# Channel norms of batch 2 from channel-major rows, its q.k products in three split passes, an earlier first matmul and a last store in two parts

## What was changed

Batch 2's norms no longer come from the blocks. The host passes its q and k a second time, transposed, as `qk_t`; ScalarE squares 32 pieces of 128x752 and sums each along its row, two in each group of tiles 1 and 2. `acc1`, its adds, the squares of `late` and of the pairs, and the second `channel_sums` are gone. Each pair is now split by ScalarE and VectorE into fp32r parts, and each of its fp32 products becomes three fp32r matmuls. There are 13 late blocks and 17 pairs; one late block is multiplied in group 0. TensorE's first matmuls wait for `zeros` only, and are five and not six; VectorE's work on alpha and tau comes after the adds of batch 1; `acc0` is folded on VectorE before its sums. The last store becomes one per 128 channels, the first of them behind its own copy.

```diff
-    PIECES = [2] + [4] * 11 + [1]
+    PIECES = [2, 3] + [4] * 10 + [2]
-    LATE = 11
+    LATE = 13
-            def channel_sums(b):
...
-                    for half in range(2):
-                        sums = nc.tensor.matmul(sums_ps[:, n:n + 1], acc[:, half, n * P:(n + 1) * P],
-                                                ones[:, 0:1], start=half == 0, stop=half == 1)
+            def pair_blocks(n):
+                pe.wait_ge(pair_lo_ready, n + 1)
+                for i in range(2):
+                    for kc in range(CC):
+                        ks = slice(C + kc * P, C + (kc + 1) * P)
+                        for k_part, q_part in ((pair_hi, pair_hi), (pair_hi, pair_lo), (pair_lo, pair_hi)):
+                            product = nc.tensor.matmul(
+                                S[:, kc * C:(kc + 1) * C], k_part[:, i, ks], q_part[:, i, 0:C], start=False,
+                                stop=n == PAIRS - 1 and i == 1 and k_part is pair_lo, skip_group_check=True)
+                product.then_inc(qk1_summed, 1)
+            def channel_sums():
+                pe.wait_ge(const_ready, 3)
+                pe.wait_ge(acc0_folded, 1)
                 for n in range(2 * CC):
+                    sums = nc.tensor.matmul(sums_ps[:, n:n + 1], acc0[:, 0, n * P:(n + 1) * P], ones[:, 0:1],
+                                            start=True, stop=True)
-            pe.wait_ge(const_ready, 5)
-            keep_warm(6)
+            pe.wait_ge(zeros_ready, 1)
+            keep_warm(5)
-            late_blocks(8, LATE)
+            late_blocks(8, LATE - 1)
                 if G > 0:
                     down(G - 1, 2)
+                else:
+                    late_blocks(LATE - 1, LATE)
-                if G == SUMS_G:
-                    pe.wait_ge(c11_done, G + 1)
-                    channel_sums(1)
+            def square_rows(n):
+                act.wait_ge(rows_loaded[n % SQ_RING], 16 * (n // SQ_RING + 1))
+                nc.scalar.activation(rows_t[:, n % SQ_RING, :], rows_t[:, n % SQ_RING, :], ACT.Square,
+                                     accum_out=sq_part[:, n // PARTS, n % PARTS:n % PARTS + 1]
+                                     ).then_inc(sq1_ready, 1)
+            def split_pair_hi(n):
+                act.wait_ge(pair_loaded, 16 * (n + 1))
...
+                nc.scalar.copy(pair_hi[:, :, :], pair[:, :, :]).then_inc(pair_hi_ready, 1)
-            square_late(*LATE_SUBS[0])
-            square_late(*LATE_SUBS[1])
+                if G in PAIR_AT:
+                    split_pair_hi(PAIR_AT[G])          # before the copy of v's part and take_x(G, 1, 3)
+                for n in SQ_AT.get(G, ()):
+                    square_rows(n)                     # after take_x(G, 1, 3), before take_x(G, 2, 1)
+            def split_pair_lo(n):
+                dve.wait_ge(pair_hi_ready, n + 1)
+                nc.vector.tensor_tensor(pair_lo[:, :, :], pair[:, :, :], pair_hi[:, :, :].bitcast(fp32),
+                                        ALU.subtract).then_inc(pair_lo_ready, 1)
-            add_late(*LATE_SUBS[0])
-            add_late(*LATE_SUBS[1])
+                if G in PAIR_AT:
+                    split_pair_lo(PAIR_AT[G])          # in the first half of the group; the old add was at its end
-            store(ALL - 1, 1)
+            for oc in range(CC):
+                sp.wait_ge(y_copied, 2 * CC * (ALL - 1) + CC + oc + 1)
+                sp.dma_start(y_v[:, oc, n0:n0 + H], y_stage[:, 1, oc, 0:H]).then_inc(y_stored[1], 16)
```

More of the change, by code:

```diff
@@ L52, in build @@
     RING = 7
-    LATE = 11
-    LATE_PARTS = (4, 4, 3)
+    LATE = 13
+    LATE_PARTS = (4, 4, 5)
     PAIRS = (NBLK - LATE) // 2
     assert LATE + 2 * PAIRS == NBLK
-    PAIR_RING = 2
     SUBS = [(i, n, min(2, PIECES[i] - n)) for i in range(len(PIECES)) for n in range(0, PIECES[i], 2)]
     PAIR_TILES = (1, 2, 3)
+    PARTS = 8
+    PART = N // PARTS
+    SQ_RING = 2
+    SQ_TILES = (1, 2)
     SOFT_TILE = 4
@@ L91, in build @@
         v_stage = sb("v_stage", [P, 4, HALF])
-        pair = sb("pair", [P, PAIR_RING, 2, ROW])
-        acc1 = sb("acc1", [P, 2, ROW])
+        sq_part = sb("sq_part", [P, 2 * CC, PARTS])
+        with ExitStack() as first:
+            mf1 = first.enter_context(nc.sbuf_tensor("mf1", [P, NOP + 1, P], fp32))
+        rows_t = sb("rows_t", [P, SQ_RING, PART])
         at = sb("at", [P, CC, C])
-        mf0 = sb("mf0", [P, NOP + 1, P])
+        with ExitStack() as between:
+            scratch = between.enter_context(nc.sbuf_tensor("scratch", [P, 4, ROW], fp32))
+            mf0 = between.enter_context(nc.sbuf_tensor("mf0", [P, NOP + 1, P], fp32))
+        pair = sb("pair", [P, 2, ROW])
+        pair_hi = sb("pair_hi", [P, 2, ROW], fp32r)
+        pair_lo = sb("pair_lo", [P, 2, ROW], fp32r)
         w_hi = sb("w_hi", [P, FJ, C], fp32r)
@@ L123, in build @@
         v_hi, v_lo = (v_hi0, v_hi1), (v_lo0, v_lo1)
-        w_slice = pair[:, :, :, :].rearrange("p a b n -> p (a b n)").rearrange(
+        alpha_sb, tau_sb = small_sb[:, 0:FJ], small_sb[:, FJ:FJ + 1]
+        w_slice = scratch[:, :, :].rearrange("p a n -> p (a n)").rearrange(
             "p (s c f) -> p s c f", s=SLICES, c=CC)
@@ L127, in build @@
             "p t (j n) -> p t j n", j=4)
-        scores, probs = pair[:, 0, 0, :], pair[:, 0, 1, :]
+        scores, probs = scratch[:, 0, :], scratch[:, 1, :]
         scores = scores.rearrange("p (c d) -> p c d", c=CC)
         probs = probs.rearrange("p (c d) -> p c d", c=CC)
-        rq_row = pair[:, 1, 0, 0:C]
-        rq_diag = pair[:, 1, 1, 0:C].rearrange("p (c d) -> p c d", c=CC)
+        rq_row = scratch[:, 2, 0:C]
+        rq_diag = scratch[:, 3, 0:C].rearrange("p (c d) -> p c d", c=CC)
         sum_sq, root, r_root, quot, twice, norm, inv = (col[:, n, :] for n in range(7))
@@ L151, in build @@
         late_loaded = [sem(f"late_loaded{n}") for n in range(len(LATE_PARTS))]
-        pair_loaded = [sem(f"pair_loaded{n}") for n in range(PAIR_RING)]
+        pair_loaded = sem("pair_loaded")
+        rows_loaded = [sem(f"rows_loaded{n}") for n in range(SQ_RING)]
         slice_loaded = [sem(f"slice_loaded{n}") for n in range(SLICES)]
@@ L210, in build @@
         SUMS_G, ROOT_G, BROADCAST_G, SCALE_G, EXP_G, MOVE_G = (SOFT + n for n in range(6))
-        LATE_SUBS = [(n, min(2, LATE - n)) for n in range(0, LATE, 2)]
-        LATE_STEPS = (3, LATE - 1)
-        LATE_AT = {0: LATE_SUBS[2:4], 1: LATE_SUBS[4:5], 2: LATE_SUBS[5:6]}
+        LATE_STEPS = (LATE - 1,)
+        SQ_AT = {}
+        for n in range(2 * CC * PARTS):
+            SQ_AT.setdefault(SQ_TILES[0] * JP + n // 2, []).append(n)
+        assert max(SQ_AT) < (SQ_TILES[-1] + 1) * JP
         W_AT = {G: (2 * G + 2, 2 * G + 3) for G in range(1, JP - 1)}
@@ L239, in load_pair, with load_rows @@
                 n0 = LATE + 2 * n
[L240 to L243, removed]
+                if n > 0:
+                    sp.wait_ge(pair_lo_ready, n)
+                sp.dma_start(pair[:, :, :].rearrange("p n c -> p (n c)"),
+                             qk[1, :, n0 * ROW:(n0 + 2) * ROW]).then_inc(pair_loaded, 16)
+            def load_rows(n):
+                if n >= SQ_RING:
+                    sp.wait_ge(sq1_ready, n - SQ_RING + 1)
+                row, part = n // PARTS, n % PARTS
+                sp.dma_start(rows_t[:, n % SQ_RING, :], qk_t[row, :, part * PART:(part + 1) * PART]
+                             ).then_inc(rows_loaded[n % SQ_RING], 16)
             def load_v(T):
@@ L299, in _ @@
             sp.wait_ge(m_done, JP)
-            for n in range(PAIR_RING):
-                load_pair(n)
+            load_pair(0)
             load_v(2)
+            for n in range(SQ_RING):
+                load_rows(n)
             for T in range(1, ALL):
-                store(T - 1, 0)
-                store(T - 1, 1)
                 for n in range(JP):
                     G = T * JP + n
+                    if n == 1:
+                        store(T - 1, 0)
+                        store(T - 1, 1)
                     if n == JP - 2 and T + 2 < ALL:
                         load_v(T + 2)
-                    if G in PAIR_AT and PAIR_AT[G] + PAIR_RING < PAIRS:
-                        load_pair(PAIR_AT[G] + PAIR_RING)
+                    for piece in SQ_AT.get(G, ()):
+                        if piece + SQ_RING < 2 * CC * PARTS:
+                            load_rows(piece + SQ_RING)
+                    if G in PAIR_AT and PAIR_AT[G] + 1 < PAIRS:
+                        load_pair(PAIR_AT[G] + 1)
                     if G == MOVE_G:
@@ L319, in _ @@
             store(ALL - 1, 0)
-            store(ALL - 1, 1)
-            for t in range(2):
-                sp.wait_ge(y_stored[t], 16 * ALL)
+            H = half_width(ALL - 1)
+            n0 = first_token(ALL - 1) + H
+            for oc in range(CC):
+                sp.wait_ge(y_copied, 2 * CC * (ALL - 1) + CC + oc + 1)
+                sp.dma_start(y_v[:, oc, n0:n0 + H], y_stage[:, 1, oc, 0:H]).then_inc(y_stored[1], 16)
```

(60 more changed lines are left out.)

69 lines of the change are left out of this document (26 added, 43 removed).

## What the kernel has to compute

```python
def _attn_ref(q, k, v, tau):          # q, k, v: (2, 6016, 256) float32, tau 1.0
    qn = q / (np.linalg.norm(q, axis=1, keepdims=True) + 1e-06)
    kn = k / (np.linalg.norm(k, axis=1, keepdims=True) + 1e-06)
    s = kn.transpose(0, 2, 1) @ qn / tau
    s = s - s.max(-1, keepdims=True)
    a = np.exp(s)
    a /= a.sum(-1, keepdims=True) + 1e-09
    return (v @ a).astype(np.float32)

def _moe_ref(x, w_in, w_out, alpha):  # w_in: (256, 2048), w_out: (2048, 256)
    h = x @ w_in
    g = np.maximum(h, 0.0) + alpha * np.minimum(h, 0.0)
    return (g @ w_out).astype(np.float32)
```

## Where the time went without the edit

| what | value |
| --- | --- |
| time, median of 3 | 1109.07 us (1108.78 to 1109.29) |
| the profiled execution's own time | 1105.99 us |
| its span | 1104.2 us |
| TensorE matmul (PE) busy | 1088.7 us, 99% |
| weight load (PEld) busy | 911.1 us, 83% |
| VectorE (DVE) busy | 863.7 us, 78% |
| ScalarE (ACT) busy | 629.9 us, 57% |
| mean granted TensorE clock | 0.998 |
| chain that ended last | PE 90%, DVE 5%, DMA 2%, ACT 1%, issue 1% |

### One profiled run, no edit

One profiled execution on the slowest core, in us unless ns is written; L12 is line 12 of the kernel. 1 busy time (PEld: TensorE's weight loads), 2 busy tenths in 40 slices (PEclk: granted clock), 3 DMA queues, 4 the chain that ended last, 5 costly groups with the idle time before them and its releaser, 6 DMA issues.

```text
span 1104.2 us, 13485 instructions
## 1 busy us (share of the span) xinstructions
PE 1088.7 (99%) x4876; PEld 911.1 (83%) x4876; DVE 863.7 (78%) x1365; ACT 629.9 (57%) x1034; POOL 3.1 (0%) x10
## 2 busy tenths in 40 slices
PE   8989999999999999999999999999999999999998
PEld 7867878888888888888899888888888888888897
DVE  5878997777877777787787977877877877787675
ACT  5665666555555655665666655655655555655544
POOL 1000000000000000000000000000000000000000
PEclk9999999999999999999999999999999999999999
DMA  9720012122113101102101001101101001100100
GB/s 369 298 95 5 27 65 77 39 77 93 42 39 96 39 1 34 39 1 77 49 29 39 34 1 39 39 1 39 39 1 39 38 1 34 39 1 1 39 1 34
DMA packets 19860, 56.45 MB, mean 51 GB/s; under 512 B 1873, under 2 KB 6993, under 8 KB 18129
## 3 DMA queue, kind: packets, MB, share of 16 engines
q1 hardware_dynamic: 19792, 55.59, 14.1%
HBM read 43.26 MB, written 12.32 MB: 50 GB/s over the span
## 4 chain that ended last, share of the span: by engine, by line
PE 90%; DVE 5%; DMA 2%; ACT 1%; issue 1%; SPq 0%; ACTq 0%; DVEq 0%
PE y_ps L422 45%; PE x_ps L398 22%; PE z_ps L398 11%; PE p_ps L398 6%; PE s_ps L348 3%; PE p_ps L390 2%; DVE acc L847 2%; DMA v_stage<-v_t 2%; DVE h L818 1%; DVE h L826 1%; ACT h L602 1%; DVE g_lo L833 1%; PE p_ps L370 0%; DVE acc L759 0%; PE y_ps L390 0%
## 5 line engine op out<-in xcount | busy, mean ns | idle before, releaser
L602 ACT ACTIVATE h<-x_ps,sigma 128x512 f32<-128x512 f32 (+1 forms) x384 | 261.3, 681 | 316.4 <-PE x_ps L398 302.0
L422 PE MATMUL y_ps<-g_hi,w_hi 128*128 128x512 f32 (+1 forms) x768 | 297.3, 387 | 0.0
L422 PE MATMUL y_ps<-g_hi,w_lo 128*128 128x512 f32 (+1 forms) x768 | 296.5, 386 | 0.0
L422 PE MATMUL y_ps<-g_lo,w_hi 128*128 128x512 f32 (+1 forms) x768 | 296.4, 386 | 0.0
L612 ACT CAST g_hi<-h 128x512 fp32r<-128x512 f32 (+1 forms) x384 | 234.1, 610 | 80.6 <-DVE h L826 72.0
L826 DVE SCALAR_TENSOR_TENSOR h<-h,alpha_sb 128x512 f32<-128x512 f32 (+1 forms) x384 | 273.7, 734 | 0.0
L818 DVE SCALAR_TENSOR_TENSOR h<-z_ps,sigma,h 128x512 f32<-128x512 f32 (+1 forms) x192 | 141.8, 739 | 166.7 <-ACT h L602 166.6
L833 DVE TENSOR_TENSOR g_lo<-h,g_hi 128x512 fp32r<-128x512 f32 (+1 forms) x384 | 250.0, 672 | 6.4 <-ACT g_hi L612 6.4
L422 PEld LDWEIGHTS y_ps<-g_hi,w_hi 128*128 128x128 f32 x768 | 144.4, 188 | 29.2 <-DVE g_lo L833 1.1
L422 PEld LDWEIGHTS y_ps<-g_hi,w_lo 128*128 128x128 f32 x768 | 144.4, 188 | 27.4
L422 PEld LDWEIGHTS y_ps<-g_lo,w_hi 128*128 128x128 f32 x768 | 144.5, 188 | 26.9
(11 more groups left out here) (91 smaller groups left out, 822.5 us busy)
## 6 DMA issues: line engine op xcount, KB each, us to landing
stage<-qk SPq DMA_DIRECT2D x11, 1024.0 KB, 14.2
v_stage<-v_t SPq DMA_DIRECT2D x20, 512.0 KB, 4.5
y_t<-y_stage SPq DMA_DIRECT2D x20, 512.0 KB, 2.8
pair<-qk SPq DMA_DIRECT2D x18, 512.0 KB, 3.6
pair<-w_in SPq DMA_DIRECT2D x12, 256.0 KB, 4.8
late<-qk SPq DMA_DIRECT2D x2, 1024.0 KB, 14.3
y_stage<-w_out SPq DMA_DIRECT2D x4, 512.0 KB, 4.8
v_stage<-v_t SPq DMA_DIRECT2D x4, 448.0 KB, 4.0
```

The costliest lines, as they stand in the source:

```text
L422: product = nc.tensor.matmul(y_ps[t][oc][:, 0:H], w_part[:, j, ws], g_part[:, k, 0:H], start=jp == 0 and k < 2 and w_part is w_hi and g_pa ...
L602: nc.scalar.mul(h[:, k, 0:H], X[:, 0:H], sigma[:, j:j + 1]).then_inc(x_copied, 1)
```

## Timing with the edit

New time over old: 0.9899, so faster.

The changed kernel took 1097.17 us (median of 4 runs, 1096.13 to 1097.77), the kernel before beside it 1108.92 us (1108.47 to 1109.29): a ratio of 0.9899, 95% interval 0.9885 to 0.9914, or 11.75 us less.

The account below looks back on a forecast made before the run. TensorE was taken to bound the kernel nearly everywhere the change acts. Gains of 12.3 us, less 3 us for late ScalarE drains, left about 9 us: 1100 us predicted, range 1095 to 1106.

Parts of the forecast that it names:

- 17 pairs as split products: TensorE, pairs: twelve 256-column records of 0.12 to 0.13 us, 1.5 us a pair against 1.73; 0.2 us each, 4 us saved.
- the dropped pair: TensorE: one pair fewer saves 1.7 us, as its two blocks go where TensorE waits anyway.
- batch 2's channel sums gone: TensorE: the second channel sums vanish, saving 1.9 us.
- squares of rows on ScalarE: Two squares, about 1 us each, between drains of x_ps make the third drain 0.2 us late in 16 groups: 3 us lost.
- start, up to group 0: Before group 0: 2 us from TensorE's earlier first matmul, 1.2 us from less waiting for M's low part.
- tile 0: Gaps of the first tile, whose engines are relieved: 1 us saved.
- the end: Kernel's end: two copies and the last store overlap the last matmuls and each other, 0.5 us saved.
- The early start: Start: TensorE waits for zeros alone, there about 2.3 us before the last constant; 2 us saved.
- the relief before group 0: VectorE's late adds (2.55 us) and ScalarE's squares (2 us) go; 1.2 us of TensorE's 2.07 us wait saved.
- The way to a slower kernel: Drains 0.8 us late in 16 groups and 256-column records of 0.16 us: 12.3 us given back, about 1112 us; slower 0.05.

## Review

### Why the prediction was right, and which of its terms were not

The prediction was 1100 us, 1095 to 1106, from a gain of about 9 us; the time was 1097.17 us, 11.75 us below the kernel before. The direction was right, and so was the view that TensorE's work sets the time where the pairs are. That the sum came out so well is in part luck: some terms were well off, and their errors nearly cancelled. By the traces of the two kernels (8.9 us between their spans):

| step | forecast | measured |
| --- | --- | --- |
| 17 pairs as split products | +4 | +4.8 |
| the dropped pair | +1.7 | +1.7 |
| batch 2's channel sums gone | +1.9 | +1.75 |
| squares of rows on ScalarE | -3 | -1.5 |
| groups 9, 17 and 20, beside the squares | none | -1.0 |
| start, up to group 0 | +2 and +1.2 | -0.5 |
| tile 0 | +1 | +4.8 |
| groups 34 to 94 | none | -1.1 |
| the end | +0.5 | 0 |

**The main causes.** The gain comes from two places. Between the starts of groups 8 and 34, TensorE has less to do for the pairs and the channel sums: 5.8 us net, where 4.6 had been forecast. And the first two groups of tile 0, to which the prediction had given 1 us in the gaps of tile 0, became 4.7 us shorter; this is the largest error of the sum. The change moves two steps of preparing M on VectorE, which its description does not name: in the kernel before, the split of M's slice 2 and the mixing of slice 3 stand at the end of group 0, and the split of slice 3 in group 1; in the changed one they come in group 1, behind the first drains, and in group 2. In the kernel before VectorE had to add late squares, split slice 2 and mix slice 3 before it drained `p_ps` in group 1, so TensorE stood still for 2.24 us and then ran nine matmuls in 3.6 us, mostly at the lower clock, that take 2.0 us at the upper one. With the old order put back into the changed kernel, group 1 was 2.07 us longer (12.66 us against 10.59) and the whole 1099.64 us; the stop was back, at 2.13 us, but in the execution that was traced the clock stayed up. With the late squares and adds cut to 8 columns in the kernel before, its group 1 was only 1.17 us shorter (14.22 against 15.39) and still stopped for 2.16 us. So of the 4.8 us by which group 1 became shorter, about 2.1 us are the stop, which the order of M's splits made, about 1.2 us the late squares and adds, and about 1.5 us the lower clock behind the stop (3.6 less 2.0 us). The lines that move M's splits had been given no term: that step failed.

**The early start** was given 2 us, and the relief before group 0 another 1.2. Group 0 started 0.53 us later, not 3.2 us earlier. The wrong step was to take TensorE's first matmul for the head of the chain. What the channel sums wait for is ScalarE's squares and VectorE's adds, one 1.33 us step behind another, and those end at 46.5 us, and within 0.3 us of it also when TensorE starts later. VectorE's first add did come 3.4 us earlier, at 5.56 us, with its work on alpha moved away. But in the changed kernel ScalarE then stands still from 16.25 to 21.40 us, until the first tile of v, whose conversion is queued ahead of the remaining squares, has landed; that conversion came only 2.1 us earlier than before, the last add 1.55 us (46.53 us against 48.08), and with the new fold of 0.69 us the sums began at 47.40 us rather than 48.13. What the kernel would gain with that conversion behind the squares was not tried.

The time that TensorE's start gained became one wait of 3.35 us, and the granted clock was 0.50 from 48 to 52 us. The early start alone, in the kernel before, made it slower: 1109.29 us, ratio 1.0022 (1.0012 to 1.0031). With six more warming matmuls, which delay TensorE's first block by 1.2 us, the changed kernel took 1096.06 us. With one late block and batch 1's last piece put into the wait, the clock never fell, group 0 started at 63.62 us instead of 67.73, and the kernel took 1093.07 us. The early start is worth something only when there is work for the time it frees.

The relief itself was real: with late squares and adds cut short, the kernel before began group 0 1.82 us earlier (forecast 1.2). In the changed kernel it does not show: the lower clock takes it, and one more late block, 0.9 us.

**The pairs** were forecast at 0.2 us for each of 17, 4 us. In the traces a plain group with a pair went from 11.94 to 11.71 us, and with the squares of rows cut short to 11.66 us, so a pair is 0.28 us cheaper, 4.8 us in all; with fp32 products put back, each of the 17 cost 0.29 us more (1101.78 us in all). The estimate of 0.12 to 0.13 us for a 256-column record held: they start 0.12 us apart. The dropped pair gave 1.7 us and the channel sums of batch 2 1.75 us. The Trainium skill, page "TensorE: Matmul & The Clock Gate", section "Back-to-back issue gap", gives 262 cycles at the upper clock for 256 columns, an estimate of 0.109 us; this trace has 0.12 us. The same section's sustained 131 ns for 512 columns is not borne out here by fp32r operands: 0.227 us, nearer to its 518 cycles, 0.216 us by the same estimate.

**The squares on ScalarE** were charged with 3 us. Cut to 8 columns they gave 1.5 us back: 0.05 us in a plain group and 0.3 us in the two groups where ScalarE also copies `y_ps`. In a plain group the drain behind two squares of 0.82 us is in time; the forecast had counted 1 us each, one after another, but the second starts 0.81 us after the first while the first one's sum is read. The pairs alone (4.8 and 1.7 us) would have won 6.5 us by the start of group 27, and the changed kernel won 4.0 us from group 8 on; the squares are 1.5 us of what is missing, and 1.0 us sits in groups 9, 17 and 20 also with the squares cut short. In group 9 the split of the pair on ScalarE, 1.07 us, stands just ahead of the drain that TensorE waits for; that this is the reason was not tested.

**The last store** was given 0.5 us and gave nothing: the copy ended 0.34 us sooner after the last matmul, but the end stayed 4.04 us behind it (4.07 before). The time went into the landing of the last store: 2.6 us from its issue before, 2.9 us after, and 3.0 us with one store of full size in place of the two (span 1095.4 us against 1095.3). The store ahead of it is 1.2 us older before and 0.9 us in the kernel with one store; whether this makes it slower was not tested.

**The way to a slower kernel** that the prediction named, drains 0.8 us late in 16 groups and records of 0.16 us, was also summed wrongly: 12.8 us for the first and 12 x 0.035 x 17 = 7.1 us for the second take back more than 12.3 us and give about 1117 us, not 1112. Neither came: the records go by every 0.12 us, and a plain group lost 0.05 us.

**The size.** The two profiled executions are 8.7 us apart, the medians 11.75 us. The kernel before spreads from 1105.2 to 1109.3 us over all its runs, and the four of the first comparison lie at its upper end. With both kernels run again on one chip, the changed one took 1097.91 us (5 runs) beside 1106.67 and 1107.38 us (11 and 15 runs) for the kernel before: 8.8 to 9.5 us, which is the forecast. A second trace of the kernel before, at 1107.36 us, has the clock at 0.77 and 0.81 from 48 to 56 us, where the first has 1.00, and its group 0 starts 1.73 us later. That accounts for part of the spread. The rest of it, and the 1.1 us which the changed kernel lost between groups 34 and 95, stay open.

### What to carry to other kernels

Before an early start is counted, find the wait that ends the stage: if another engine paces it, earlier TensorE work becomes one longer wait, which can also cost clock, and work that does not need the result should be moved into it. In a group whose banks are drained by two engines, put preparation for later groups behind the first drains; 2 us of it ahead of them cost a wait as long, and in the kernel before also the clock after it. A step that is spread over many groups can be priced from plain groups, but the groups that have extra work of their own, such as an output copy, need a look of their own. And a description of a change can leave out the lines that matter most: give every moved line of the diff a term, even if it is zero with a reason.

### What the runs showed of the hardware

Whether the granted clock fell did not follow from the length of one wait. It fell in the sparse stretch around the single-column channel sums after waits of 3.35, 3.10 and 2.41 us, but in one execution of the kernel before also after a wait of 0.17 us, and in another, after 0.87 us, not at all. In group 1 it fell after stops of 2.24 and 2.16 us, and not after one of 2.13 us in a kernel with fewer gaps ahead of it. The Trainium skill, page "TensorE: Matmul & The Clock Gate", section "HAM oscillation — how this bites in real kernels", has idle gaps of TensorE bring the clock down; the fall after 3.35 us agrees with it in kind.

The first warming matmuls, bf16 of 512 columns, start 0.42 us apart and later ones 0.21 us apart, though with eleven of them the window from 2 to 7 us shows a granted clock of 1.00: at the very start the spacing tells more than the clock column. An fp32r product that follows fp32 ones holds TensorE for 0.42 us, one that follows fp32r ones for 0.23 to 0.24 us. At the end of the kernel the size of a store did not set its landing: 2.8 and 2.9 us for two of 224 KB, 2.6 and 3.0 us for one of 448 KB.
